# Routing two of four batches an iteration sooner, and another order for the 24 scatters of token rows

### What is the reference?

```python
# attention: batch 4, heads 8, seq 768, head_dim 48
for t in range(S):
    cur = np.einsum('bhd,bhe->bhde', u[None] * kt, vt)
    y[:, :, t] = np.einsum('bhd,bhde->bhe', rt, state + cur)
    state = wt[:, :, :, None] * state + np.einsum('bhd,bhe->bhde', kt, vt)
...
# 3072 tokens of 384, 8 experts, F = 1024
logits = xn @ en.T / tau
expert_idx = np.argmax(logits, axis=1)
...
for e in range(E):
    mask = expert_idx == e
    h = np.maximum(x[mask] @ w1[e], 0.0)
    out[mask] = gate_w[mask, None] * (h @ w2[e])
...
# second layer, d_ff = 2048
h = x @ w_in
sp = np.where(h > 20.0, h, np.log1p(np.exp(np.minimum(h, 20.0))))
g = h * np.tanh(sp)
return (g @ w_out).astype(np.float32)
```

### What does the change do?

The first batch is chosen whole in iteration 4 and the second in iteration 8, where the last part of each choice had been left to iteration 5 or 9; counting and positions move with them. Ten scatters (tiles 0 to 9) instead of seven sit between GpSimd's multiplications. Tiles 10 and 11 follow these, tiles 12 to 14 wait for the last pair's fifth state as 12 to 17 did, and tiles 15 to 23 wait for the last positions, which only 18 to 23 had to.

```diff
@@ -64,10 +64,10 @@
 C_PIDX = C_PARITY + E
 C_BIAS = C_PIDX + 32
 GROUPS = ((0, 1), (1, 2), (2, 3), (3, 4))
-PARTS_AT = {4: (0, (0, 1)), 5: (0, (2,)), 8: (1, (0, 1)), 9: (1, (2,)), 12: (2, (0, 1, 2))}
-CHOOSE_AT = (5, 9, 12)
-AHEAD = {11: (0,), 12: (1,), 13: (2,), 14: (3,), 15: (4, 5, 6)}
-BEFORE_HOLD = 12
+PARTS_AT = {4: (0, (0, 1, 2)), 8: (1, (0, 1, 2)), 12: (2, (0, 1, 2))}
+CHOOSE_AT = (4, 8, 12)
+AHEAD = {10: (0,), 11: (1,), 12: (2,), 13: (3, 4), 14: (5, 6), 15: (7, 8, 9)}
+AFTER_STATES, AFTER_CHOICE = 12, 15
 MOST = CH * max(b1 - b0 for b0, b1 in GROUPS)
 C_FIRST = C_BIAS + 8
 C_SUM = C_FIRST + 1
@@ -456,8 +456,10 @@
                 receptance(it + 2)
                 product_rk(it + 2)
         for t in range(max(max(x) for x in AHEAD.values()) + 1, NT):
-            if t == BEFORE_HOLD:
+            if t == AFTER_STATES:
                 pool.wait_ge(s_st, (CH - 1) * SLOTS)
+            if t == AFTER_CHOICE:
+                pool.wait_ge(s_rt, RT_ALL * len(GROUPS))
             scatter(t)
 
         all_landed(pool)
```

### What does the profiler show before the change?

How to read it: one execution, slowest core, us unless ns; L and a number is a source line. 1 busy time by engine, 2 the same in 40 slices (tenths; PEclk the granted TensorE clock), 3 DMA queues, 4 the chain that set the end, 5 groups by cost and what they waited for, 6 DMA issues and landing times. The chain is left out here.

```text
span 924.7 us, 17569 instructions
## 1 busy us (share of the span) xinstructions
PE 875.9 (95%) x5643; PEld 777.5 (84%) x5644; DVE 554.1 (60%) x1090; ACT 540.2 (58%) x1090; POOL 475.7 (51%) x273
## 2 busy tenths in 40 slices
PE   2899999889999999999998999999999999999994
PEld 2688888678989989899897898898898898898893
DVE  5799999753333433334346766666666666666653
ACT  2354555434344443444447777887887887877871
POOL 2576798776683566668001433633633633633633
PEclk9799999989999999999999999999999999999998
DMA  8579783554542534454203001001001001000000
GB/s 225 146 219 249 207 242 117 187 188 140 181 156 77 198 113 147 147 175 144 79 27 120 1 1 34 34 0 34 34 0 34 34 0 35 34 0 1 35 1 34
DMA packets 31284, 88.65 MB, mean 96 GB/s; under 512 B 3856, under 2 KB 16112, under 8 KB 31216
## 3 DMA queue, kind: packets, MB, share of 16 engines
q1 hardware_dynamic: 18976, 65.35, 23.7%
q10 hardware_dynamic: 9168, 12.84, 4.1%
q0 software_dynamic: 3072, 9.59, 2.8%
HBM read 70.39 MB, written 17.36 MB: 95 GB/s over the span
## 5 line engine op out<-in xcount | busy, mean ns | idle before, releaser
L487 POOL TENSOR_TENSOR gl<-gg,gh 128x512 fp32r<-128x512 f32 x96 | 154.3, 1607 | 288.4 <-DVE gh L1083 288.4
L1073 DVE SCALAR_TENSOR_TENSOR am<-am,yz 128x512 f32<-128x512 f32 x96 | 70.6, 735 | 125.0 <-ACT am L664 125.0
L1359 PE MATMUL ps<-whi,gh 128*128 128x384 f32 x384 | 131.8, 343 | 3.1 <-POOL gl L487 3.1
L1361 PE MATMUL ps<-whi,gl 128*128 128x384 f32 x384 | 130.0, 339 | 0.0
L1360 PE MATMUL ps<-wlo,gh 128*128 128x384 f32 x384 | 129.6, 338 | 0.0
L1279 PE MATMUL ps<-xh,whi 128*128 (+1 forms) x288 | 115.9, 402 | 2.9 <-DVE gg L1079 2.9
L1280 PE MATMUL ps<-xl,whi 128*128 (+1 forms) x288 | 114.8, 399 | 0.0
L1281 PE MATMUL ps<-xh,wlo 128*128 (+1 forms) x288 | 114.0, 396 | 0.0
L440 POOL TENSOR_TENSOR wlo<-raw,whi 128x1536 fp32r<-128x1536 f32 x32 | 111.9, 3496 | 2.7
L673 ACT ACTIVATE tn<-ps 128x512 f32<-128x512 f32 x96 | 57.2, 595 | 59.9 <-PE ps L1281 57.1
L447 POOL TENSOR_SCALAR whi<-raw 128x1536 fp32r<-128x1536 f32 x32 | 47.3, 1478 | 86.4 <-PE ps L1281 79.3
(11 more groups left out here) (159 smaller groups left out, 1939.7 us busy)
## 6 DMA issues: line engine op xcount, KB each, us to landing
raw<-in_wall SPq DMA_DIRECT2D x40, 768.0 KB, 4.5
rkb<-in_rk SPq DMA_DIRECT2D x16, 672.0 KB, 6.6
expert_out<-yo ACTq DMA_DIRECT2D x31, 194.0 KB, 2.5
xg<-expert_rows ACTq DMA_DIRECT2D x29, 198.0 KB, 3.0
decay<-in_wdec SPq DMA_DIRECT2D x16, 338.6 KB, 3.7
vt_in<-in_vt SPq DMA_DIRECT2D x16, 336.0 KB, 6.5
vb<-in_vv SPq DMA_DIRECT2D x16, 288.0 KB, 6.4
xin<-expert_out SPq DMA_DIRECT2D x5, 776.0 KB, 4.4
```

What stands on the lines that cost most here:

```text
L487: nc.gpsimd.tensor_tensor(gl[:, f % 4], gg[:, :], gh[:, f % 4].bitcast(F32), ALU.subtract).then_inc(s_gl, 1)
L1073: nc.vector.scalar_tensor_tensor(out=am[:, par], in0=am[:, par], scalar=0.75, in1=yz[:, par], op0=ALU.add, op1=ALU.mult).then_inc(s_rr, 1)
L1359: pe.matmul(o, high, hi, start=(f == 0), stop=False)
L1361: last = pe.matmul(o, low, hi, start=False, stop=(f == FT2 - 1))
```

### How fast was the old version?

| what | value |
|---|---|
| time, median of 3 runs | 925.95 us (924.4 to 927.04) |
| the profiled execution's own time | 926.48 us |
| its span | 924.7 us |
| TensorE, VectorE, ScalarE, GpSimd busy | 875.9, 554.1, 540.2, 475.7 us |
| attention part | about the first 180 us |
| experts' part | about 182 to 500 us |
| dense layer | from there to the end |
| the 24 scatters | 118.7 to 191.6 us, 956 to 2716 ns each |

### What happened to the run time?

New time over old: 1.0106, so slower.

The changed kernel takes 937.79 us in the median of 22 runs, the kernel before 925.83 us beside it: slower, with a ratio of 1.0106 and a 95% interval of 1.0081 to 1.0131. The profiled execution took 938.42 us, its span is 936.6 us instead of 924.7. Of the 22 runs 21 took 936.0 to 942.9 us and one took 928.48 us; what follows explains the 21, as the profiled execution took as long as they did.

The account below looks back on a forecast made before the run. It took VectorE and TensorE to pace attention, and GpSimd's scatter order to decide when the second pair's rows can be fetched. Terms 0 + 0 + 1.3 = +1.3 us on 925.95 gave 927.3 us, between 924.8 and 929.6.

Parts of the forecast that it names:

- Choosing the first two batches sooner: In the attention iterations: moves three or so small VectorE operations between neighbouring iterations and removes none; counted as 0.
- A second scatter in GpSimd's pause: In attention: at 1.26 us a turn it starts GpSimd's test about 0.3 us later, which VectorE should absorb; counted as 0.
- The hold: Tiles 15 to 17 wait for the last positions, so the second pair's rows land at 194.2; TensorE waits 1.3 us more.
- both terms: Second pair's rows: held scatters start from 184.34, the fetch goes out near 190.4 and lands 3.8 us on, at 194.2.
- the third pair would meet no further wait: Third pair's rows ready at 203.8, before their old turning at 204.70, which now comes later; no wait added.
- The strongest way to the other side: Sooner choices and fewer scatters beside the last pair save 0.3 us in several attention iterations, fetch in time: 924.0 us.

### Why was the prediction wrong?

The main cause of the measured loss is an order of two engines that the change tipped over: in iteration 9 VectorE's scan came 0.30 us behind its forerunner, a GpSimd scatter ran in the gap, and three GpSimd multiplications then went ahead of the scan. It took 7.29 us instead of 1.75, TensorE waited 3.39 us for the ranks that VectorE reads behind it and then ran at half its clock, which cost another 6.81 us in the iteration that followed. That is 8.99 us of the 11.96 between the medians (937.79 and 925.83 us): with one wait that keeps GpSimd's test behind the scan, and all else as changed, the kernel took 928.80 us.

- Choosing the first two batches sooner was counted as 0, since it moves small VectorE operations between iterations and removes none. This step failed. The sum of VectorE's work stayed, but about 1 us of it (126.50 to 127.49 us in the trace of before) left the place just ahead of the keys' product and the scan of iteration 9. It had made the scan follow the product without a gap, at 128.26, with the last state copied by 128.20. Without it VectorE came to the scan before that state was there and waited. With the choices moved alone the kernel took 933.97 us and the scan 7.28 us.
- A second scatter in GpSimd's pause was to delay the test by 0.3 us, which VectorE should absorb. This failed as well. The pause was read as spare time, but what runs in it decides who is first. With the ten scatters ahead alone, choices and hold as before, the median was 941.68 us, and in the profiled run two scans took 7.22 and 5.42 us and the keys once 4.11. The trace of before shows how close the two engines are there: the scan began 0.16 us ahead of the test (128.26 against 128.42).
- The hold, tiles 15 to 17 waiting for the last positions, was forecast at +1.3 us and costs 1.83 by the medians (928.80 with it, 926.97 without, both with the wait that keeps GpSimd's test behind the scan); in the traces the stretch from the first pair's hidden product to the turning of the second pair's rows grew by 1.90 us (8.36 to 10.26), while the spans of the two kernels with that wait leave 0.8. The mechanism was right: with these tiles late the fetch of the second pair's rows goes out later, and TensorE waits for it. Beside the changed kernel's trace both terms were short: from the first held scatter to the fetch 6.32 us (193.66 to 199.98) against 6.06 reckoned, and 4.32 us on to the turning (204.30) against 3.8.
- That the third pair would meet no further wait was right: it was turned 11.66 us late, the second 11.40.
- The strongest way to the other side, 924.0 us by smoother attention iterations, did not come. With the wait for the scan and without the hold, so with the choices and the ten scatters as changed, the kernel took 926.97 us, ratio 0.9992 (0.9959 to 1.0024): no gain that can be measured.

The 11.96 us are so divided: 8.99 for the scans, 1.83 for the hold, and the rest, 926.97 - 925.83 = 1.14 us, for choices, scatters and the wait for the scan, a rest within the interval above.

The page SBUF — State Buffer of the Trainium skill, section "SBUF: two separate sides", says that VectorE instructions with two SBUF inputs and GpSimd instructions take a shared pair of ports as an exclusive lock for a whole instruction, and that the loser blocks. The traces agree as to the blocking: the scan of 1.76 us alone took 3.04 to 3.25 us behind one GpSimd multiplication, and the test of 1.65 us took 3.02 behind a scan. The same section of the Trainium skill gives the ports to whichever starts first. The lost scan does not fit that: it began at 128.80, the test at 129.41, and the test went ahead.

Open is what decides whether the waiting VectorE instruction gets its turn between two GpSimd ones. It did in iteration 6 of the kernel before (scan begun at 101.82, 3.11 us), and it did not in the cases above. Open is also what the scatter does in it. All four scans of over 7 us were asked for 0.29 to 0.39 us behind their forerunner while a scatter ran, but with the tests kept back a scan asked for in the same way took 1.77 us. And without the scatter ahead of pair 12's test one run took 928.52 us and four 937.6 to 941.1; none of the four was seen in a trace.

### What carries over to other kernels?

An engine's pause before a shared-port instruction is no free slot: look which of the two engines starts first there and by how much, and do not count on a lead of a few tenths of a microsecond: the scan that lost was 0.61 us ahead of the test. Where three instructions of one engine stand back to back and one of the other must come between, order them with a semaphore; here that wait took away 9 us and cost at most 1.1, what was left of the loss without the hold. Moving work that "only changes place" is safe only where it did not fill a gap in front of something that races.

### What did the runs show of the hardware that was not expected?

- A waiting VectorE instruction can be passed over by more than one GpSimd instruction: the scan of 1.76 us took 3.04 to 3.25 us behind one, 5.42 behind the rest of a test and two more, and 7.22 to 7.29 behind the end of a scatter and three multiplications; the keys of 0.95 us took 4.11 behind two. The passing GpSimd instructions ran at their undisturbed 1.65, 1.70 and 1.82 us.
- A scatter that GpSimd issues did not delay a scan by itself: four scans that ran beside one for 0.7 to 0.9 us took 1.76 or 1.77 us, with the multiplications kept back.
- A pause of 3.39 us of TensorE was followed by a granted clock of 0.50 of full from 140 to 150 us, and the iteration behind it took 16.19 us instead of 9.38. That iteration lost 6.81 us, twice the wait that came before it.
- A kernel can take two times by such a race: the changed one 928.48 us once and 936.0 to 942.9 us in 21 runs; with the scans put ahead of the tests all 12 lay within 3.2 us. That the six longer runs of the kernel before are the same race fits their size, but none of them was seen in a trace.
